# Expert layers in units of 256 rows with a transposed hidden product

## What was changed

The rows of an expert behind the first slot are taken in units of 256 rows (`pair_unit`), and an odd slot at the end of an expert alone (`lone_unit`). In a pair, 128 x 128 blocks of w1 stand and the 256 transposed rows move, so that h comes out transposed and is not transposed again; y is formed as before, for each half of the rows in a bank of its own. In a lone unit the arithmetic is as before; the second half of the unit has no rows, but it is loaded (from rows of zeros), transposed, split and scattered (to indices out of bounds) as well. `slot_table` goes; each engine reads the counts of an expert ahead of that expert's units: three on TensorE, up to five on ScalarE and VectorE. The weights of the next expert are split in the first pair of an expert, or in its lone unit where it has no pair. The table behind the counts has more columns.

```diff
-        def slot_table(eng):
-            n = [eng.value_load(RT[0:1, e:e + 1], min_val=0, max_val=NT) for e in range(NE)]
...
+        def counts_at(eng, e):
+            pairs = eng.value_load(RT[0:1, R_PAIRS + e:R_PAIRS + e + 1], min_val=0, max_val=NT)
+            lone = eng.value_load(RT[0:1, R_LONE + e:R_LONE + e + 1], min_val=0, max_val=1)
+            begin = eng.value_load(RT[0:1, R_FROM + e:R_FROM + e + 1], min_val=1, max_val=NUNIT)
+            return pairs, lone, begin
...
         # TensorE
-            pe.wait_ge(table_ready, 1)
-            n, first = slot_table(pe)
-            pe.wait_ge(hlo_done, 2)
-            y_lo().then_inc(y_done, 1)
-            x_slot(1, PS[5])
+            pe.wait_ge(hlo_done, 3)
+            y_lo().then_inc(y_done, 2)
+            x_unit(1)
+            pe.wait_ge(table_ready, 1)
...
+            def pair_unit(e, u):
+                w = e % 2
+                pe.wait_ge(elo_done, N2 * e + 4)
+                pe.wait_ge(xslo_done, 2 * u + 1)
+                for q in range(4):
+                    for f in (2 * q, 2 * q + 1):
+                        for n in range(3 * KT):
+                            k, i = n // 3, n % 3
+                            c = k * DFF + f * P
+                            ww, x = ((EH1[w], XSH), (EL1[w], XSH), (EH1[w], XSL))[i]
+                            last = nc.tensor.matmul(
+                                PS[q][:, f % 2 * 256:f % 2 * 256 + 256].rearrange("p (a n) -> p a n", a=2),
+                                ww[:, c:c + P], x[:, :, k, :], start=n == 0, stop=n == 3 * KT - 1)
+                    last.then_inc(h_done, 1)
+                pe.sem_inc(ht_done, 2)
+                pe.wait_ge(elo_done, N2 * e + N2)
+                pe.wait_ge(out_ready, 2 * u + 1)
+                for side, bank in ((0, PS[4]), (1, PS[6])):
+                    if side:
+                        x_unit(u + 1)
+                    for f in range(FT):
+                        if side == 0 and f % 2 == 0:
+                            pe.wait_ge(hlo_done, 4 * u + f // 2)
+                        at = f * 256 + side * P
+                        for i, (x, ww) in enumerate(((HH, EH2[w]), (HH, EL2[w]), (HL, EH2[w]))):
+                            last = nc.tensor.matmul(bank[:, :], x[:, at:at + P], ww[:, f * D:f * D + D],
+                                                    start=f == 0 and i == 0, stop=f == FT - 1 and i == 2)
+                    last.then_inc(y_done, 1)
...
-            with pe.If(n[0] > 1):
-                with pe.Fori(1, n[0]) as k:
-                    slot(0, k)
-            for e in range(1, NE):
-                with pe.If(n[e] > 0):
-                    with pe.Fori(0, n[e]) as k:
-                        slot(e, first[e] + k)
+            for e in range(NE):
+                pairs, lone, begin = counts_at(pe, e)
+                with pe.If(pairs > 0):
+                    with pe.Fori(0, pairs) as k:
+                        pair_unit(e, begin + k)
+                with pe.If(lone > 0):
+                    lone_unit(e, begin + pairs)
...
         # ScalarE
+            def pair_unit(e, u, begin, follows):
+                for q in range(4):
+                    act.wait_ge(h_done, 4 * u + q)
+                    if q == 0:
+                        act.sem_inc(hrelu_done, 2)
+                    nc.scalar.activation(HH[:, q * 512:q * 512 + 512], PS[q][:, :], ACT.Relu).then_inc(hhi_done, 1)
+                    if follows is not None:
+                        with act.If(follows > 0):
+                            splits_hi(e, begin, (2 * q, 2 * q + 1))
+                x_unit_hi(u + 1)
...
         # VectorE
+            def pair_unit(e, u, follows):
+                out_index(u)
+                for q in range(4):
+                    c = slice(q * 512, q * 512 + 512)
+                    dve.wait_ge(hhi_done, 4 * u + q)
+                    stt(HL[:, c], PS[q][:, :], 0.0, HH[:, c].bitcast(F32), ALU.max,
+                        ALU.subtract).then_inc(hlo_done, 1)
+                    if follows is not None:
+                        with dve.If(follows > 0):
+                            splits_lo(e, (2 * q, 2 * q + 1))
+                dve.wait_ge(y_done, 2 * u + 2)
+                out_half(0, PS[4], 1)
+                x_unit_lo(u + 1)
+                dve.wait_ge(y_done, 2 * u + 3)
+                out_half(1, PS[6], 1)
+                dve.wait_ge(out_ready, 2 * u + 3)
+                meta_now(u + 1)
...
         # GpSimd
-                pool.indirect_dma_start(out, bass.IndirectOffsetOnAxis(ap=OIDX[:, 0:1], axis=0), OSB[:], None,
-                                        bounds_check=last_row, oob_is_err=False).then_inc(scattered, 16)
+                for side in range(2):
+                    pool.wait_ge(out_ready, 2 * u + 2 + side)
+                    pool.sem_inc(passed_pool, 1)
+                    pool.indirect_dma_start(out, bass.IndirectOffsetOnAxis(ap=OIDX[:, side:side + 1], axis=0),
+                                            OSB[:, side, :], None, bounds_check=last_row,
+                                            oob_is_err=False).then_inc(scattered, 16)
```

More of the change, by code:

```diff
@@ L44 @@
 NSLOT = NT + NE - 1
-NS = NSLOT + 1
+NU = 16
+NUNIT = (NSLOT + NE) // 2 + 1
+assert NUNIT < NU
 CAP = B * S
@@ L121, in moe_program @@
         REVX = place("REVX", [P, NE])
-        TV = [place(f"TV{i}", [P, 16]) for i in range(7)]
-        TB = [place(f"TB{i}", [P, NS * NE]) for i in range(4)]
+        BASE = place("BASE", [P, NE])
+        TAB = place("TAB", [P, 6 * NE + 1])
+        RAB = place("RAB", [P, 2, NE])
+        TV = [place(f"TV{i}", [P, 16]) for i in range(6)]
+        TB = [place(f"TB{i}", [P, NU * NE]) for i in range(5)]
+        x2f = top[0]
         X2F = place("X2F", [P, 4, XGW])
@@ L130, in moe_program @@
         XLO = [place(f"XLO{i}", [P, KT, 256], F32R) for i in range(2)]
[L131 to L142, removed]
+        half = KT * 256
+        XR = place("XR", [P, 2, XGW], at=split)
+        XSH = place("XSH", [P, 2, KT, P], F32R, at=split + 2 * half)
+        XSL = place("XSL", [P, 2, KT, P], F32R, at=split + 3 * half)
+        HH = place("HH", [P, 2 * DFF], F32R, at=split + 4 * half)
+        HS = place("HS", [P, DFF], at=split + 4 * half + DFF)
+        HL = place("HL", [P, 2 * DFF], F32R, at=x2f)
+        OSB = place("OSB", [P, 2, D], at=outs)
+        assert 2 * XGW <= 2 * half and 2 * DFF <= 2 * half and 2 * DFF <= 4 * XGW and 2 * D <= 8 * P
         ring = top[0]
@@ L287, in pair_col, with units_at, late_at @@
             return g * 256 + g // (NPAIR // B) + 1
-        def slot_table(eng):
-            n = [eng.value_load(RT[0:1, e:e + 1], min_val=0, max_val=NT) for e in range(NE)]
[L292 to L295, removed]
+        def counts_at(eng, e):
[3 more added lines that the diff above has]
+            return pairs, lone, begin
+        def units_at(eng, e):
+            return eng.value_load(RT[0:1, R_UNITS + e:R_UNITS + e + 1], min_val=0, max_val=NT)
+        def late_at(eng, e):
+            return eng.value_load(RT[0:1, R_LATE + e:R_LATE + e + 1], min_val=0, max_val=NT)
         def mix_col(n):
@@ L369, in _ @@
             sp.wait_ge(first_ready, 1)
-            x = which(3 * NE + 1)
+            x = which(R_FIRST)
             sp.wait_ge(xf_done[0], NPAIR)
@@ L378, in _ @@
             for e in range(1, NE):
-                n = sp.value_load(RT[0:1, e:e + 1], min_val=0, max_val=NT)
-                x = which(2 * NE + 1 + e)
+                n = units_at(sp, e)
+                x = which(R_X + e)
                 with sp.If(n > 0):
@@ L603, in mix, with x_rows, x_first, x_unit @@
                     x2_transposed(2 * g, g, 2 if odd else 0, first)
[L605 to L610, removed]
+            def x_rows(half, bank):
                 for k in range(KT):
                     last = nc.tensor.transpose(bank[:, k * P:(k + 1) * P],
-                                               XR[:, k * P:(k + 1) * P], ident)
+                                               XR[:, half, k * P:(k + 1) * P], ident)
                 last.then_inc(xst_done, 1)
+            def x_first():
+                pe.wait_ge(relu_done, 4 * NPAIR)
+                pe.wait_ge(xr_loaded, 16)
+                x_rows(0, PS[1])
+            def x_unit(u):
+                pe.wait_ge(xr_loaded, 32 * u + 16)
+                x_rows(0, PS[5])
+                x_rows(1, PS[7])
             mix(0, False, True, False)
@@ L626, in h_passes @@
                     c = k * DFF + part * 512
-                    last = nc.tensor.matmul(PS[part][:, :], x[:, k, :], ww[:, c:c + 512],
+                    last = nc.tensor.matmul(PS[part][:, :], x[:, 0, k, :], ww[:, c:c + 512],
                                             start=n == 0, stop=n == 11)
@@ L643, in y_passes @@
                     c = f * D
-                    last = nc.tensor.matmul(PS[4][:, :], x[:, f, :], ww[:, c:c + D],
```

(209 more changed lines are left out.)

188 lines of the change are left out of this document (104 added, 84 removed).

## The computation

```
# x2: (2, 768, 512) output of the second layer; w1: (8, 512, 1024); w2: (8, 1024, 512)
logits = x2 @ w_gate                      # which expert, and its probability p
gate   = sigmoid(x2 @ w_local)
for each row s of a sequence:
    e = argmax(logits[s]) if s == 0 or gate[s] < 0.5 else expert of row s - 1
    h = max(x2[s] @ w1[e], 0)             # 1024
    out[s] = softmax(logits[s])[e] * (h @ w2[e])
```

## Baseline

| | before |
|---|---|
| time, median of 3 runs (lowest to highest) | 474.22 us (472.9 to 476.28) |
| profiled execution, its own time | 475.35 us |
| its span in the profile | 473.7 us |
| mean granted TensorE clock, of full speed | 0.97 |
| PE (TensorE matmul) busy | 433.5 us, 92% of the span |
| DVE (VectorE) busy | 290.5 us, 61% |
| ACT (ScalarE) busy | 219.3 us, 46% |
| chain that ended last | PE 68%, DVE 12%, DMA 11%, issue 5% |
| w1 products (L627) in that chain | 17% |
| w2 products (L644) in that chain | 18% |
| transposes of h (L635) in that chain | 3% |

### One profiled run, no edit

One profiled execution on the slowest core, in us unless ns is written; L12 is line 12 of the kernel. 1 busy time (PEld: TensorE's weight loads), 2 busy tenths in 40 slices (PEclk: granted clock), 3 DMA queues, 4 the chain that ended last, 5 costly groups with the idle time before them and its releaser, 6 DMA issues.

```text
span 473.7 us, 9988 instructions
## 1 busy us (share of the span) xinstructions
PE 433.5 (92%) x3732; PEld 359.0 (76%) x3732; DVE 290.5 (61%) x681; ACT 219.3 (46%) x327; POOL 52.3 (11%) x70
## 2 busy tenths in 40 slices
PE   3786999998999999999999699999999999999991
PEld 2665887996988989889777477777777877777770
DVE  3578776784768767688677365225722393747951
ACT  2455577436255472553742173225422463738730
POOL 0000000000101001011011010111111211101010
PEclk9979799999899999999999899999999999999996
DMA  8989533999950905402911696113821274765610
GB/s 319 328 286 407 181 104 90 320 402 405 352 193 14 386 1 209 192 3 67 352 47 44 234 361 227 44 44 81 293 92 44 41 252 175 215 216 178 219 29 12
DMA packets 25027, 88.36 MB, mean 187 GB/s; under 512 B 3294, under 2 KB 3422, under 8 KB 24992
## 3 DMA queue, kind: packets, MB, share of 16 engines
q1 hardware_dynamic: 19344, 71.85, 41.9%
q0 software_dynamic: 5360, 16.04, 10.3%
q10 hardware_dynamic: 288, 0.02, 0.0%
HBM read 56.32 MB, written 32.62 MB: 188 GB/s over the span
## 4 chain that ended last, share of the span: by engine, by line
PE 68%; DVE 12%; DMA 11%; issue 5%; ACT 3%; SPq 1%; POOL 0%; POOLq 0%; DVEq 0%; ACTq 0%
PE PS L644 18%; PE PS L627 17%; PE PS L469 9%; PE PS L536 8%; PE PS L519 4%; PE PS L635 3%; DMA RAW<-wmix 2%; DVE EL L1162 2%; PE PS L612 2%; DMA VV<-tiles 2%; DMA XR<-expert_rows 1%; DMA WGB<-wrows 1%; DVE KK L1012 1%; DMA STC<-ST 1%; DMA FL<-AB 1%
## 5 line engine op out<-in xcount | busy, mean ns | idle before, releaser
L1162 DVE TENSOR_TENSOR EL<-ERAW,EH 128x1024 fp32r<-128x1024 f32 x56 | 66.5, 1218 | 2.8 <-ACT EH L836 2.8
L836 ACT ACTIVATE EH<-ERAW 128x1024 fp32r<-128x1024 f32 x56 | 57.6, 1056 | 13.4 <-PE PS L644 8.8
L1238 DVE TENSOR_TENSOR HL<-PS,HH 128x512 fp32r<-128x512 f32 x32 | 22.0, 690 | 63.0 <-ACT HH L850 63.0
L469 PE MATMUL PS<-XHI,WHI 128*128 128x256 f32 x192 | 55.4, 289 | 0.0
L469 PE MATMUL PS<-XHI,WLO 128*128 128x256 f32 x192 | 53.9, 281 | 0.0
L469 PE MATMUL PS<-XLO,WHI 128*128 128x256 f32 x192 | 53.9, 281 | 0.0
L627 PE MATMUL PS<-EH,XSH 128*128 128x512 f32 x128 | 52.1, 407 | 1.4 <-DVE XSL L1168 1.4
L644 PE MATMUL PS<-EH,HH 128*128 128x512 f32 x120 | 51.1, 426 | 1.5 <-DVE EL L1162 0.6
L627 PE MATMUL PS<-EL,XSH 128*128 128x512 f32 x128 | 50.7, 396 | 0.0
L627 PE MATMUL PS<-EH,XSL 128*128 128x512 f32 x128 | 50.6, 395 | 0.0
L644 PE MATMUL PS<-EL,HH 128*128 128x512 f32 x120 | 47.3, 394 | 0.0
(11 more groups left out here) (161 smaller groups left out, 828.9 us busy)
## 6 DMA issues: line engine op xcount, KB each, us to landing
ERAW<-wexp SPq DMA_DIRECT2D x56, 512.0 KB, 5.5
expert_rows<-ZR SPq DMA_DIRECT2D x6, 4112.0 KB, 15.9
QK<-tiles SPq DMA_DIRECT2D x12, 656.0 KB, 5.8
VV<-tiles SPq DMA_DIRECT2D x12, 520.0 KB, 6.3
RAW<-wmix POOLq DMA_DIRECT2D x10, 512.0 KB, 5.4
XR<-expert_rows POOLq DMA_DIRECT2D x17, 257.0 KB, 3.0
WGB<-wrows SPq DMA_DIRECT2D x9, 256.0 KB, 4.9
CO<-consts SPq DMA_DIRECT2D x1, 340.0 KB, 4.0
```

The lines of the kernel that those rows point to most:

```text
L469: last = nc.tensor.matmul(PS[q % 2][:, half * 256:half * 256 + 256], w[:, c:c + P], x[:, k, :], start=n == 0, stop=n == 11)
L836: nc.scalar.activation(expert_part(EH1, EH2, w, c), ERAW[c][:], ACT.Copy).then_inc(ehi_done, 1)
L1162: nc.vector.tensor_tensor(expert_part(EL1, EL2, w, c), ERAW[c][:], expert_part(EH1, EH2, w, c).bitcast(F32), ALU.subtract).then_inc(elo_do ...
L1238: nc.vector.tensor_tensor(HL[:, 4 * part:4 * part + 4, :].rearrange("p k n -> p (k n)"), PS[2 + part][:, :], HH[:, 4 * part:4 * part + 4, ...
```

## Timing with the edit

The kernel now needs 2.4% more time.

The kernel with the change took 486.88 us (median of 4 runs, 485.15 to 488.0) and the kernel before 474.55 us (median of 4, 472.9 to 476.28): 1.0235 times as long, 95% interval 1.0182 to 1.0287. It is slower, by 1.8 to 2.9%.

What follows compares the result with a forecast made beforehand. It took TensorE's issue order as the bound. Gains of 10.6 us from six pairs and 2 us at the first slot, against 11.2 us of costs, summed to -1.4 us: forecast 473 us, range 464 to 484 us.

Steps and rivals of the forecast that it cites:

- the price of an expert's border: Where each of six later experts begins: three counts read on TensorE, 1.24 us each time, 7.4 us in all.
- three reads of counts on TensorE: At each of six later experts' borders: 3 x 3.30 / 8 = 1.24 us on the path, 7.4 us in all.
- one later split on VectorE: In the lone units: VectorE, which reads five counts, splits later, costing about 1.5 us.
- the transposes: In each lone unit: four needless transposes, 3 x 0.44 = 1.3 us in all.
- The named way to slower: Reads, branches and skipped code cost 3.30 us per border: 12.4 us more, 485 us; slower by over 1% had 0.29.
- the 3.30 us gap: Kernel before, ahead of the first slot's last products: reading eight counts held TensorE for 3.30 us.
- the products: In a pair: h 11.5 us, y 11.2 us, input transposes 0.9 us; estimated 23.8 us, a gain of 1.8 us.
- Taking the reading of eight counts off the path: At the first slot: reads move behind its last products; with one late load of rows gone, 2 us gained.
- the prediction's own way to 465 us: At the borders: the reads of counts run ahead of the matmuls instead, giving about 465 us.
- The tail: At the kernel's end: the second scatter costs 1.0 us.

## Review

### Why the prediction was wrong

It foresaw 473 us, no change, in a range of 464 to 484 us; the kernel took 486.88 us. The main cause is the three experts with one slot each: 54.7 us where three slots had taken 39.0 us. The five steady pairs won 11.0 us, but the lone units lost 15.7, and a first pair with an early wait and a longer tail did the rest. The 15.7 us are standstills of TensorE of 4.6 us, waits of TensorE for VectorE of 4.1 us, products at half the clock behind both, 6.4 us more, and needless transposes of 1.3 us, less a wait of 0.6 us that the slots had.

The step that failed is the price of an expert's border. The sum gave it three reads of counts on TensorE, one later split on VectorE and the transposes: 3.7 + 1.5 + 1.3 = 6.5 us for the three lone units, which lost 15.7 us. It had nothing for a standstill behind the skipped block, nothing for the clock, and let the first pair gain 1.8 us, where 4.2 us were lost. The other five pairs, put at -5.1 us with their three borders, brought -11.0 us. The named way to slower, six borders as costly as the 3.30 us gap, gave 485 us; that this is close to 486.88 us is luck, since three borders cost nothing and the three lone units and the first pair the rest.

**Right: the products.** Pricing 256 moving columns by the 0.120 us that they took in the mixing stage, the prediction gave 23.8 us for a pair; it was 23.4 us, against 25.56 us for two slots. Taking the reading of eight counts off the path, with the rest ahead of the first pair, was put at 2 us; up to the first h product behind the first slot 1.9 us came. That this agrees is partly luck: the 3.30 us standstill and 1.5 us of slow products behind it went, but TensorE now waits 2.3 us there for the first pair's rows.

**Wrong: the reads of counts.** Three reads on TensorE at each of six borders were put at 1.24 us a border, 7.4 us in all, on the path. They cost nothing visible, as the prediction's own way to 465 us had it. At the border between two experts with pairs, in the kernel with the change, the next h product follows the last y product without a gap, and with the long block of a pair replaced by one instruction there was none at the lone units either. The step took the 3.30 us standstill of the kernel before as the price of the reads themselves, eighths of which add up. On VectorE a count takes 0.61 us (the reads begin at 460.67, 461.28, 461.90 us and so on); if TensorE's take about as long, three are 1.8 us, an estimate, less than the 5.57 us in which it still works on the 24 products in hand, while eight are 4.9 us, more than the 2.1 us of the last eight products in hand in the kernel before. The Trainium skill's page "Advanced Engine Details and Errata" (section "Engine Queue Depths") gives TensorE a queue of 64 entries. The borders without a gap behind 24 products agree.

**Missed: the long block that is skipped.** The prediction named the skipping of a block of code as the way to slower, at 2.06 us more at each of six borders, and put slower by over 1% at 0.29. It came, but elsewhere: gaps of 2.56 and 2.07 us, both where the long block of a pair (144 products and 8 transposes) is skipped for an expert without one. With that block replaced by one instruction for the experts without pairs, the reads and the branch left as they were, both gaps went. The Trainium skill's page "Runtime: NRT & Kernel Launch" (section "Instruction fetch mechanics") says that a taken branch out of the instruction pages at hand stalls the engine until the target is loaded. The runs agree as far as they go: five packets of instructions fewer moved on queue q8 (25 for 30) when the gaps vanished, and a packet of 16 KB started on that queue in the microsecond in which each gap began (419 to 420 and 439 to 440 us; with constant counts on ScalarE and VectorE alone 415 to 416 and 433 to 434 us). But one also moved at the third skip (455 to 456 us), which has no gap, the records do not say whose instructions a packet carries, and the edit shortened the whole program too. So that the long block makes the gaps is shown; that it does so by a late load is likely and not shown.

**Mis-sized: VectorE.** "A later split on VectorE, which reads five counts, about 1.5 us" was 3.41 us of waiting in the third lone unit, while VectorE read five counts there, and would have been more: with the gaps of TensorE taken away alone TensorE waited 9.2 us for VectorE in the three units, and the time hardly moved (483.64 us). With constant counts on ScalarE and VectorE alone the wait in all three fell from 4.1 to 0.3 us and the time to 476.72 us, though 2.9 us of that came from a clock that stayed low for a shorter time behind the gaps; with both, the three units took 40.2 us and the kernel 469.76 us.

**Missed: the clock.** Nothing in the sum stood for it, since the kernel before ran its slots at a granted clock of 1.00 without a break. But it had shown the price: behind its 3.30 us standstill ahead of them eight products took 3.63 us, at a granted clock of 0.61 and 0.53 (264 to 266 and 266 to 268 us), where the kernel with the change takes 2.11 us for them. Behind the 2.56 us gap the clock read 0.50 (1.2 GHz), and 18 products took 7.27 us for 4.20; the 14 behind the second gap took 4.97 us for 3.27, and the 12 products and four transposes behind the wait for VectorE 5.06 us for 3.46. That is 3.1 + 1.7 + 1.6 = 6.4 us, more than the two gaps.

**Missed: a wait moved ahead of the work.** The prediction let the first pair run like the others. In the slots, VectorE waited for the earlier scatter only just ahead of the output copy; in a pair it does so first of all. At the first pair that scatter, issued only 3.7 us after VectorE had begun to wait, behind the loads of rows, and while 4 MB of weights were under way, let VectorE stand 10.13 us and the pair took 31.1 us. With the copy of the indices put behind the low parts of h the pair took 26.2 us and the kernel 480.51 us.

**The tail** was put at 1.0 us for the second scatter; it was 2.2 us from the last product to the end.

With all three losses taken away the kernel took 464.53 us, 0.9753 (0.9686 to 0.9821) of the kernel before. Two of these edits fix the routing of this input in the program, so they show where the time went and are no replacement. Open is why the third lone unit, which skips the same block as the second, has no gap of its own, and whether the 3.5 us by which the profiled run with the change was late ahead of the expert stage are more than scatter between runs.

### What to carry to other kernels

Where the path is one engine's unbroken stream of matmuls, price not only the products of a new form but the places where the stream can break: a block of code skipped, counts read by an engine that feeds it, a wait put ahead of work that does not need it. A break costs its own length and then, mostly, products at half the clock (0.15 to 3.1 us more behind the gaps here). And when two engines are late at the same border, taking away one of the causes can show next to nothing (1.8 us for the gaps alone here and 8.3 us for the reads alone, where both together gave 15.3); read what the waits name after each step, and test them together.

### What the runs showed of the hardware that was not expected

Three reads of counts on TensorE at the border of two experts cost no visible time behind 24 queued products, while eight held it 3.30 us behind eight products. On VectorE a read of one count into a register takes 0.61 us in the queue (0.30 and 0.19 us and what is between). A standstill of TensorE of 2.56 us was followed by a granted clock of 0.50 that cost another 3.07 us in one run and 1.72 us (18 products in 5.92 us) in another, and in that other run a second gap of 2.28 us cost 0.15 us (14 products in 3.42 us), so the price of such a gap varies. Skipping the shorter block of a lone unit between two experts with pairs left no gap at all.
